# Kernel study: x·W_in of the second batch by Strassen's algorithm

## The edit

The six row tiles of the second batch are paired: tile t of its first half with tile t of its second half, t = 0, 1, 2. Each pair is computed as a 2 by 2 block product over halves of the rows, of the inner dimension and of the columns, in seven steps of six matmuls of 512 columns. GpSimd forms the block differences of W_in (T1, T2, T3; DVE forms T4) and of x (S1 to S4, ten instructions of 128x256 for each t); ACT rounds them to the high part and DVE subtracts for the low part. Three partial results per t are copied from PSUM to SBUF by ACT, and DVE adds them to the other four while it negates and takes the minimum; h of these rows, negated, stands in SBUF. PE's order becomes: the turns of group 0, turns 8 and 9, pair 0, turn 10, pair 1, pair 2, turns 11 to 31. A buffer for the first rows of y moves, and the orders of GpSimd, ACT and DVE change with it. The first W2_in load now waits for the last pair.

```diff
--- before.py
+++ after.py
...
+        ROWS_AND_TURNS = [(m, []) for m in range(2 * TG - 1)] + [(2 * TG - 1, list(range(KF)))]
+        TURNS_BEFORE = ((KF, KF + 1), (KF + 2,), ())
+        LATE_TURN = KF + 3
...
-            sp.wait_ge(h_in_psum, 2 * TILES // B)
+            sp.wait_ge(hx_added, 4 * TG)
             load_w2in(0)
-            sp.wait_ge(h_in_psum, 2 * TILES)
             load_w2in(1)
             load_w2out(0)
...
+            def wt_sum(dst, x, y):
+
+                for i in range(KH):
+                    d = wt[:, T_ORDER.index(dst), i, :]
+                    high, low = (w_part(w, x, i).bitcast(F32) for w in (win_hi, win_lo))
+                    if y in W_AT:
+                        wt_add(dst, i, high, w_part(win_hi, y, i).bitcast(F32), ALU.subtract)
+                        wt_add(dst, i, d, low, ALU.add)
+                        wt_add(dst, i, d, w_part(win_lo, y, i).bitcast(F32), ALU.subtract)
+                    else:
+                        wt_add(dst, i, high, wt[:, T_ORDER.index(y), i, :], ALU.subtract)
+                        wt_add(dst, i, d, low, ALU.add)
...
+                free(1)
+                xs_add(S1, high(A21), high(A22), ALU.add)
+                xs_add(S1, old(S1), low(A21), ALU.add)
+                xs_add(S1, old(S1), low(A22), ALU.add)
+                free(2)
+                xs_add(S2, old(S1), high(A11), ALU.subtract)
+                xs_add(S2, old(S2), low(A11), ALU.subtract)
+                free(3)
+                xs_add(S4, high(A12), old(S2), ALU.subtract)
+                xs_add(S4, old(S4), low(A12), ALU.add)
+                free(4)
+                xs_add(S3, high(A11), high(A21), ALU.subtract)
+                xs_add(S3, old(S3), low(A11), ALU.add)
+                xs_add(S3, old(S3), low(A21), ALU.subtract)
...
+            wt_sum(T1, B12, B11)
             normalise_rows(0)
+            wt_sum(T2, B22, T1)
+            wt_sum(T3, B22, B12)
             normalise_rows(1)
+            pool.wait_ge(h_in_psum, 4 * TG)
+            pool.wait_ge(xlo_ready, HALVES * PAIRS)
+            for t in range(TG):
+                x_sums(t)
+            normalise_rows(2)
             w2in_blocks(0)
-            normalise_rows(2)
+            normalise_rows(3)
             y_blocks_a(0)
             y_blocks_b(0)
-            normalise_rows(3)
...
                 if ends_group(c):
+                    if c == HALVES * KF + KF:
+                        act.wait_ge(y_low_ready, 2)
+                        act.wait_ge(y_sums, 4 * KH)
                     copy_y(c // KF - 1)
...
+            def copy_h(t, k, dst):
+                if t == 0 and k == 0:
+                    act.wait_ge(wt_sums, T_HIGH_AFTER[T3])
+                act.wait_ge(hx_step, STEPS * t + k + 1)
+                if t > 0:
+                    act.wait_ge(hx_added, 4 * (t - 1) + {0: 3, 1: 2, 2: 1}[k])
+                act.activation(dst[:, :], psC[(CHAIN[k][2] + t) % 2], ACT.Copy).then_inc(hx_copied, 1)
...
+                    if c == KF - 2:
+                        wt_high(T1)
+                        wt_high(T2)
+            wt_high(T3)
+            wt_high(T4)
+            high_turned(KF)
+            for i in S_ORDER:
+                xs_high(0, i)
+            high_turned(KF + 1)
+            for t in range(TG):
+                m = 2 * TG + 2 * t
+                copy_h(t, 0, hu1)
+                if t > 0:
+                    h_square(m - 1)
+                copy_h(t, 1, hv5)
+                copy_h(t, 2, hu2)
+                if t + 1 < TG:
+                    xs_high(t + 1, S1)
+                    xs_high(t + 1, S2)
+                    xs_high(t + 1, S4)
+                h_exp(m)
+                if t == 0:
+                    high_turned(KF + 2)
+                if t == TG - 1:
+                    high_turned(LATE_TURN)
+                h_exp(m + 1)
+                h_square(m)
+                if t + 1 < TG:
+                    xs_high(t + 1, S3)
+            high_turned(LATE_TURN + 1)
+            h_square(4 * TG - 1)
+            deviation(2)
+            high_turned(LATE_TURN + 2)
+            high_turned(LATE_TURN + 3)
+            deviation(3)
+            high_turned(LATE_TURN + 4)
+            for c in range(HALVES * KF, TURNS):
+                high_turned(c)
+                if c == FIRST_STEP - 4:
+                    w2in_high(0)
...
+                    copy_chain(0, 1, v5[:, :])
+                if c == FIRST_STEP + 2:
+                    copy_chain(0, 2, u2[:, :])
...
+            def add_h(t, k, addend):
+
+                m = 2 * TG + 2 * t + (k in (4, 6))
+                x = 1 if k < 5 else 0
+                dve.wait_ge(hx_step, STEPS * t + k + 1)
+                if k < 6:
+                    dve.wait_ge(hx_copied, 3 * t + {3: 3, 4: 2, 5: 1}[k])
+                if t == 0 and k == 3:
+                    dve.wait_ge(lnt_in_psum, KF)
+                dve.tensor_tensor_reduce(
+                    out=h_row(m)[:, 512 * x:512 * (x + 1)], in0=psC[(CHAIN[k][2] + t) % 2], in1=addend[:, :],
+                    scale=-1.0, scalar=3.0e38, op0=ALU.add, op1=ALU.min, accum_out=hx[:, m % 2, x:x + 1]).then_inc(hx_added, 1)
...
                     layernorm_factors(m // TG)
...
+                    if c == KF - 2:
+                        wt4_sums()
+            wt_low(T1)
+            wt_low(T2)
+            low_turned(KF)
+            wt_low(T3)
+            dve.wait_ge(h_in_psum, 4 * TG)
+            dve.memset(zeros[:, :], 0.0).then_inc(zeros_set, 1)
+            low_turned(KF + 1)
+            wt_low(T4)
+            for i in S_ORDER:
+                xs_low(0, i)
+            for t in range(TG):
+                m = 2 * TG + 2 * t
+                add_h(t, 3, hu2)
+                add_h(t, 4, hv5)
+                add_h(t, 5, hu1)
+                h_max(m)
+                if t + 1 < TG:
+                    xs_low(t + 1, S1)
+                    xs_low(t + 1, S2)
+                if t == 0:
+                    dve.wait_ge(zeros_set, 1)
+                add_h(t, 6, zeros)
+                h_max(m + 1)
+                if t + 1 < TG:
+                    xs_low(t + 1, S4)
+                row_solu(m)
+                if t == 0:
+                    low_turned(KF + 2)
+                if t == TG - 1:
+                    low_turned(LATE_TURN)
+                row_solu(m + 1)
+                if t + 1 < TG:
+                    xs_low(t + 1, S3)
+            low_turned(LATE_TURN + 1)
+            variance(2)
+            low_turned(LATE_TURN + 2)
+            layernorm_factors(2)
+            normalise_row(2 * TG)
+            low_turned(LATE_TURN + 3)
+            variance(3)
+            low_turned(LATE_TURN + 4)
+            layernorm_factors(3)
+            normalise_row(3 * TG)
+            for c in range(HALVES * KF, TURNS):
+                low_turned(c)
+                if c == HALVES * KF + 1:
+                    y_top_high()
+                if c == FIRST_STEP - 3:
...
+            def rows_step(t, k):
+                xb, wb, _, first = CHAIN[k]
+                if t == 0 and k == 0:
+                    pe.wait_ge(solu_ready, 4 * TG)
+                if t > 0 and k < 2:
+                    pe.wait_ge(hx_added, 4 * t - 1 + k)
+                if k in (2, 3, 4):
+                    pe.wait_ge(hx_copied, 3 * t + k - 1)
+                if k in (5, 6):
+                    pe.wait_ge(hx_added, 4 * t + k - 4)
+                if t == 0 and wb in T_ORDER:
+                    pe.wait_ge(wt_lo_ready, T_ORDER.index(wb) + 1)
+                if xb in S_ORDER:
+                    pe.wait_ge(xs_lo_ready, 4 * t + S_ORDER.index(xb) + 1)
+                dst = psC[(CHAIN[k][2] + t) % 2]
...
+                    pe.matmul(dst, x_hi, w_hi, start=(first and i == 0), stop=False, skip_group_check=True)
+                    pe.matmul(dst, x_lo, w_hi, start=False, stop=False, skip_group_check=True)
+                    last = pe.matmul(dst, x_hi, w_lo, start=False, stop=(i == KH - 1), skip_group_check=True)
+                last.then_inc(hx_step, 1)
+
...
+            for t in range(TG):
+                for c in TURNS_BEFORE[t]:
+                    turn(c)
+                    y_product(c - 1)
+                for k in range(STEPS):
+                    rows_step(t, k)
+            for c in range(LATE_TURN, TURNS):
+                turn(c)
+                y_product(c - 1)
+                if c >= FIRST_STEP:
+                    chain(0, c - FIRST_STEP)
             y_product(TURNS - 1)
...
```

More of the change, by code:

```diff
@@ L148, in fused_layers_kernel @@
             22 * KB_, ("u1", [P, GT], F32), ("v5", [P, GT], F32), ("u2", [P, GT], F32), ("hid_x", [P, 2, GT], F32))
-        (hid_y,), _ = place(141 * KB_, ("hid_y", [P, 2, GT], F32))
+        (hid_y,), _ = place(109 * KB_, ("hid_y", [P, 2, GT], F32))
         hid = [hid_x, hid_y]
@@ L154, in fused_layers_kernel, with x_part, w_part, h_row @@
             144 * KB_, ("g_hi", [P, GSLOTS, 2 * GT], F32R), ("g_lo", [P, GSLOTS, 2 * GT], F32R))
```

(143 more changed lines are left out.)

126 lines of the change are left out of this document (49 added, 77 removed).

## The program it belongs to

```python
# q, k, v: (2, 8, 768, 64); attention with a window of 16 and 24 block summaries
attn_out = _attn_ref(q, k, v)                                       # (2, 8, 768, 64)
x = attn_out.transpose(0, 2, 1, 3).reshape(1536, 512)
h = x @ w_in                                                        # w_in (512, 1024)
h_max = np.max(h, axis=-1, keepdims=True)
e = np.exp(h - h_max)
solu = h * e / (np.sum(e, axis=-1, keepdims=True) + 1e-09)
mu = np.mean(solu, axis=-1, keepdims=True)
var = np.mean((solu - mu) ** 2, axis=-1, keepdims=True)
y = ((solu - mu) / np.sqrt(var + 1e-06) * g_ln) @ w_out             # w_out (1024, 512)
h2 = y @ w2_in                                                      # w2_in (512, 2048)
g = np.where(h2 > 0.0, h2, np.exp(np.minimum(h2, 0.0)) - 1.0)
out = g @ w2_out                                                    # w2_out (2048, 512)
```

## The kernel as it stood

| | us |
|---|---|
| time, median of 3 (lowest to highest) | 492.38 (491.76 to 493.23) |
| the profiled execution's own time | 494.9 |
| span of the profile | 492.8 |
| PE busy | 480.5 (98%) |
| DVE busy | 312.7 (63%) |
| ACT busy | 269.3 (55%) |
| POOL busy | 192.9 (39%) |

### One profiled run, no edit

One profiled execution on the slowest core, in us unless ns is written; L12 is line 12 of the kernel. 1 busy time (PEld: TensorE's weight loads), 2 busy tenths in 40 slices (PEclk: granted clock), 3 DMA queues, 4 the chain that ended last, 5 costly groups with the idle time before them and its releaser, 6 DMA issues.

```text
span 492.8 us, 8319 instructions
## 1 busy us (share of the span) xinstructions
PE 480.5 (98%) x3138; PEld 415.4 (84%) x3138; DVE 312.7 (63%) x678; ACT 269.3 (55%) x483; POOL 192.9 (39%) x187
## 2 busy tenths in 40 slices
PE   8999899999999999999999999999999999999997
PEld 7666666788898998989999989898998899889985
DVE  3678678278635435466778669778666776676450
ACT  2788687256725435474674555466536654345432
POOL 3789979931050023273044492344123441240000
PEclk9999899999999999999999999999999999999999
DMA  9999995000100000210041122121224212210003
GB/s 202 189 200 207 230 232 203 1 1 0 45 0 1 0 2 0 86 43 2 0 172 43 44 86 86 43 87 43 87 85 172 70 59 86 70 59 6 38 1 128
DMA packets 52091, 38.28 MB, mean 78 GB/s; under 512 B 34140, under 2 KB 44380, under 8 KB 51548
## 3 DMA queue, kind: packets, MB, share of 16 engines
q1 hardware_dynamic: 52052, 37.76, 29.1%
HBM read 34.60 MB, written 3.15 MB: 77 GB/s over the span
## 4 chain that ended last, share of the span: by engine, by line
PE 75%; POOL 7%; SPq 5%; DVE 5%; DMA 3%; issue 2%; ACT 2%; POOLq 0%; DVEq 0%; ACTq 0%
PE bank L1440 9%; PE bank L1439 9%; PE bank L1438 9%; PE bank L1422 8%; PE bank L1423 8%; PE bank L1421 8%; PE bank L1393 4%; PE bank L1395 4%; PE bank L1394 4%; PE bank L1211 3%; POOL vblocks L530 3%; PE bank L1213 3%; PE bank L1212 3%; DMA vblocks<-in_v 3%; SPq L373 2%; SPq L379 2%
## 5 line engine op out<-in xcount | busy, mean ns | idle before, releaser
L642 POOL TENSOR_TENSOR wraw<-wraw 128x256 f32<-128x256 f32 x64 | 77.6, 1213 | 135.1 <-DMA wraw<-in_w_in 131.2
L1440 PE MATMUL bank<-vhi,g_lo 128*128 128x512 f32 x192 | 76.1, 396 | 0.0
L1423 PE MATMUL bank<-yhi,wlo 128*128 128x384 f32 x224 | 74.9, 334 | 0.0
L1438 PE MATMUL bank<-vhi,g_hi 128*128 128x512 f32 x192 | 74.6, 389 | 0.0
L1439 PE MATMUL bank<-vlo,g_hi 128*128 128x512 f32 x180 | 71.0, 394 | 0.0
L1422 PE MATMUL bank<-ylo,whi 128*128 128x384 f32 x210 | 70.6, 336 | 0.0
L1421 PE MATMUL bank<-yhi,whi 128*128 128x384 f32 x210 | 70.2, 334 | 0.0
L1393 PE MATMUL bank<-lnt_hi,wout_hi 128*128 128x384 f32 x128 | 45.7, 357 | 1.3 <-DVE lnt_lo L1068 1.3
L1091 DVE TENSOR_TENSOR wlo<-wraw,whi 128x896 fp32r<-128x896 f32 x30 | 39.9, 1364 | 9.9 <-ACT whi L789 9.8
L635 POOL TENSOR_SCALAR ln<-ln,st 128x1024 f32<-128x1024 f32 x9 | 13.5, 1515 | 77.6 <-DVE st L1055 77.6
L1395 PE MATMUL bank<-lnt_lo,wout_hi 128*128 128x384 f32 x128 | 43.1, 337 | 0.0
(11 more groups left out here) (136 smaller groups left out, 1024.0 us busy)
## 6 DMA issues: line engine op xcount, KB each, us to landing
wraw<-in_w_in SPq DMA_DIRECT2D x32, 256.0 KB, 2.8
vraw<-in_w_out SPq DMA_DIRECT2D x15, 512.0 KB, 3.4
vblocks<-in_v SPq DMA_DIRECT2D x15, 256.0 KB, 5.6
kraw<-in_k SPq DMA_DIRECT2D x16, 192.0 KB, 6.6
qraw<-in_q SPq DMA_DIRECT2D x16, 192.0 KB, 4.3
out<-osb SPq DMA_DIRECT2D x12, 256.0 KB, 2.1
vw<-in_v SPq DMA_DIRECT2D x7, 384.0 KB, 7.4
win_raw<-in_w_in SPq DMA_DIRECT2D x4, 512.0 KB, 5.2
```

Of the source, the lines that this page charges most:

```text
L642: pool.tensor_tensor(w[:, :, dst, :], w[:, :, x, :], w[:, :, y, :], ALU.subtract).then_inc(w2in_sums, 1)
L1423: last = pe.matmul(dst, wlo[s][:, i, wb, :], yhi[b][:, yb, i, :], start=False, stop=(i == KH - 1), skip_group_check=True)
L1438: pe.matmul(dst, g_hi[:, n % GSLOTS, cols], vhi[s][:, odd, :], start=first, stop=False)
L1440: last = pe.matmul(dst, g_lo[:, n % GSLOTS, cols], vhi[s][:, odd, :], start=False, stop=final)
```

## On the chip

The edit cost 2.5% of the run time.

The changed kernel takes 504.7 us (504.28 to 504.84) against 492.4 us (491.76 to 493.23): 1.0247 times as long, 95% interval 1.023 to 1.0265, so 12.3 us slower. The profiled execution has a span of 503.0 us and a time of 504.82 us.

What follows compares the result with a forecast made beforehand. It took PE, 98% busy with almost no idle time between 120 and 290 us, as the bound. 492.4 - 4.1 - 1 + 4.5 + 1 + 3 + 3 was given as near 498.5, taken as 498.0 us, 492.5 to 502 in 8 of 10 cases.

Steps and rivals of the forecast that it cites:

- 18 matmuls of 512 columns go, 4.1 us: On PE, 18 of 144 matmuls of 512 columns are removed, at 0.2275 us each: 4.1 us less.
- The first product of pair 0 that needs a sum of x (S1) waits for it, 4 to 5 us: Pair 0: S1 is ready at 154 to 155 us, PE stands still from about 149.5: 4 to 5 us lost.
- GpSimd begins its sums of x at 142.45 us: Ahead of pair 0: GpSimd's ten x sums start once group 1 is normalised, end at 150.5 to 152.5 us.
- TensorE reaches pair 0 by turns of 2.42 us from 141.1: PE ends turn 7 near 141.1 us, then turns of 2.42 us, three products and one 1.37 us step, until about 149.5.
- Pairs 1 and 2 wait about 1 and 3 us for the copy of the first product: Between pairs, ACT does exponentials, a square and a conversion before copying the next pair's first product: about 1 and 3 us.
- After pair 2, about 3 us: After pair 2, five turns (12.1 us) cover group 2's chain up to normalising, and DVE delays low parts: about 3 us lost.
- 1 us of today's waits goes: Around the last group, perhaps 1 us of the small waits in the kernel before goes too.
- The sum: Whole kernel: 492.4 - 4.1 - 1 + 4.5 + 1 + 3 + 3, given as near 498.5 us, taken as 498.

## Afterwards

### Why the prediction was right in direction and wrong in size

It forecast slower, 498.0 us in a range of 492.5 to 502; measured were 504.7, 12.3 us over the kernel before and not 5.6.

The main cause of the loss is the order in which the engines beside TensorE work through the new blocks: ScalarE, VectorE and GpSimd make them ready in an order other than the one in which TensorE asks for them. TensorE therefore waits 13.3 us between 140 and 211 us (1.8 us in the same part before), and its clock falls to 1.2 GHz behind the first two of these waits, 2.1 and 5.8 us. With each block rounded and subtracted in the order of its use, the first sum of x made early, T4's sums moved from VectorE to GpSimd and the copies of partial results put ahead of the squares, the kernel took 493.4 us, 1.0012 times the kernel before, at full clock. With the statistics of the last group moved later too, it took 491.4 us. These changes were added one after another, and most were not tried alone. Of those that were, turn 9 rounded ahead of the sums gave 502.7 us, T4's sums on GpSimd 504.1, the statistics later 503.2.

The steps of the prediction, one by one:

- *18 matmuls of 512 columns go, 4.1 us.* Right: a step of six takes 1.37 us wherever nothing waits and the clock is full, and with most waits gone the kernel took less than before.
- *The first product of pair 0 that needs a sum of x (S1) waits for it, 4 to 5 us, because ScalarE rounds turn 9 only behind the last sum and VectorE does turn 9 and T4 (a block sum of W_in) ahead of S1.* The link is right: with turn 9 put ahead alone, the wait fell from 5.8 to 1.7 us. That its length came out so near is luck, as the next step shows.
- *GpSimd begins its sums of x at 142.45 us, and TensorE reaches pair 0 by turns of 2.42 us from 141.1, when turn 7 is rounded.* This is the step that failed first. GpSimd did begin at 142.08 us, but turn 7 was rounded at 137.98 us in that trace: the sums began 4.1 us behind turn 7 and not 1.3, and the ten of them took 10.7 us where the prediction had 8 to 10. The prediction took the duration of the three normalisations that come before them, 3.58 us, from a trace in which VectorE had no two-input work in SBUF beside them. In the changed kernel VectorE sums T4 at that time, they take 5.46 us (1.9 of the 2.8 us by which the sums begin later), and TensorE stands 2.1 us before turn 8, a wait of which the prediction had none. With VectorE's T work moved away alone they took 3.57 us and that wait was 0.2 us. S1 was then ready 18 us behind turn 7 where the prediction had 13 to 14, and TensorE was free for it after 12.2 us where it had 8.4: two errors of about 4 us each that nearly cancel in the wait.
- *Nothing was said of the clock.* The sum priced each wait at its own length. The clock fell to 0.50 behind the first two, and two turns and the steps of pair 0 took 3.9 us longer. In the sum this is the largest term left out. As a cause it is smaller: with unused matmuls in the wait at pair 0, one execution ran at full clock throughout and took 502.5 us, 2.2 less and not 3.9, since TensorE without the first slow stretch only stands longer before S1; the median was only about 1 us lower by the ratios (1.0224 for 1.0247).
- *Pairs 1 and 2 wait about 1 and 3 us for the copy of the first product.* Measured 0.4 and 2.5 us. With the copies put ahead of the squares, 2.8 us came back.
- *After pair 2, about 3 us.* Measured 2.5 us of waits for the low parts. Moving group 3's variance and factors two turns later took back about 2 us, alone and with the other changes.
- *1 us of today's waits goes.* The kernel before had 1.8 us of them in this part, so this was if anything too small.
- *The sum.* Its terms add up to 498.8 us, not 498.5; the forecast rounds this to 498. The slip is small beside the miss.

From turn 7 to turn 24 the changed kernel's trace is 13.4 us longer. The waits after (13.3 us), less those before (1.8) and the matmuls saved (4.1), plus the half clock (3.9), make 11.3 us. The times at which the matmuls start account for the other 2.1 us: eight waits instead of four, each about 0.27 us dearer than its listed length, make 1.1 us, and a few stops too short for that list about as much. The medians differ by 12.3 us, and the last microsecond lies in what each traced execution did ahead of turn 7 and against its median.

### What to carry to other kernels

When the bottleneck engine is 98% busy, work saved on it can be worth less than the order of the queues that feed it: here 4.1 us against about 11. List for each consumer step what it needs, and let every producer go through its work in that order, independent work moved behind. Price a wait of TensorE in a dense kernel as its length, about 0.3 us more, and perhaps work at half clock behind it: the 5.8 us wait cost 2.2 us more that way. Half clock ahead of a wait that other engines end cost nothing here. A duration for GpSimd or VectorE taken from a trace holds only as long as the other engine's two-input work beside it is the same. And compare two traces from a common event, not by their times from the start of the span.

### What the runs showed of the hardware

- GpSimd and VectorE slow each other when GpSimd works beside VectorE instructions with two inputs in SBUF. Three normalisations of 128x1024 on GpSimd took 3.57 us without such work and 5.46 us beside four VectorE sums of 128x512; a 128x256 sum 0.74 us alone and 1.6 to 1.7 us beside a low part of 128x1024, which itself took 1.66 for 1.22 us. The Trainium skill, page "GPSIMD Engine Reference", section "1. Specifications", says that the two engines share their interfaces to SBUF and contend when a VectorE instruction has two SBUF inputs; these runs agree. Which engine loses varied from run to run: with T4's sums on GpSimd, the normalisations overlapped by the low parts of T1 and T2 took 4.67 us in one kernel and 3.57 in another, where these two low parts took 3.84 us on VectorE in place of 3.27.
- TensorE's granted clock fell from 2.4 to 1.2 GHz after an idle stretch of 2.1 us as after one of 5.8 us, and came back under work. It does not fall every time: the same 2.1 us wait before turn 8 left it at 1.00 in the traces with one wait filled and with turn 9 put ahead, and so did a 2.5 us wait at pair 2 in the changed kernel itself. The Trainium skill, page "TensorE: Matmul & The Clock Gate", section "Part 1: The HAM clock gate", calls the half rate the default and says that activity lifts it; the trace agrees with both halves.
- The fall is not the same in every execution of one kernel: the fastest of four with one wait filled had a mean clock of 0.999 and took 502.5 us, the others 0.992 or 0.993 and 504.0 to 504.6. The kernel before had a fall too, at 56 to 60 us in its profiled execution, behind 2 us in which TensorE was busy for 0.91; in the same place the changed kernel was busy for 0.98 of 2 us and kept 1.00.
